# Splitting each 128-row matmul of a two-layer FFN into two 64-row matmuls on the two halves of the array

## The diff under test

Each matmul that contracted over 128 rows becomes two, one over rows 0 to 63 (LOW) and one over rows 64 to 127 (HIGH). For units 3 to 255 the new function `interleaved` issues 38 such half matmuls in alternation, LOW and HIGH always in different PSUM banks: 20 halves belong to the second product of unit u - 3 and 18 to the first product of unit u. The fifth pass of the first product, which had multiplied the 64 tail channels with a 128-row low weight, is now one 64-row matmul for each of the two banks; for this the low part of the tail weights takes one block of 128 columns (two half-height splits on GpSimd) and the high part of the tail channels is kept in a copy on the other 64 rows (`x1d`, `x2d`), which costs VectorE one more operation of 64 rows per chunk and layer. A new semaphore `s_row` keeps the two lists apart where one takes over a bank from the other. The first three units' first products and the last three units' second products keep their own functions. `ghi` and `glo` still have three buffers.

```diff
-    LAG = 2
-    NG = LAG + 1
+    LAG = 3
+    NG = 3
+    ROWS = 5
...
-    CONV_OPS = 2 * NTAP + 4
+    CONV_OPS = 2 * NTAP + 5
+    POOL_OPS = 5
+    X2_OPS = 4
...
-        wi = [sb(f"wi{l}", [P, NPAIR, 4, PW], F32R) for l in range(2)]
+        wi = [sb(f"wi{l}", [P, NPAIR, 3 * PW + P], F32R) for l in range(2)]
         wo = [sb(f"wo{l}", [P, 2 * NPAIR, 2 * D], F32R) for l in range(2)]
         x1 = sb("x1", [P, 2, 3, TOK], F32R)
         x2 = sb("x2", [P, GROUP, 3, TOK], F32R)
+        x1d = sb("x1d", [P, TOK], F32R)
+        x2d = sb("x2d", [P, GROUP // 2, TOK], F32R)
...
+        LOW, HIGH = slice(0, REST), slice(REST, P)
+        def hi_rows(c):
+            return HIGH if c % 2 else LOW
+        def lo_rows(c):
+            return LOW if c % 2 else HIGH
+        def x_of(l, c):
+            return x2[:, c % GROUP, :, :] if l else x1[:, c % 2, :, :]
+        def dup_of(l, c):
+            return x2d[:, c % GROUP // 2, :] if l else x1d[:, :]
...
-                eng.tensor_tensor(wi[l][:, j, 2:4, :].rearrange("p a n -> p (a n)"), stg_in(q),
-                                  wi[l][:, j, 0:2, :].rearrange("p a n -> p (a n)").bitcast(F32),
-                                  ALU.subtract).then_inc(s_wlo, 1)
+                eng.tensor_tensor(wi[l][:, j, 2 * PW:3 * PW], stg_in(q)[:, 0:PW],
+                                  wi[l][:, j, 0:PW].bitcast(F32), ALU.subtract).then_inc(s_wlo, 1)
+                for t, rows in enumerate((LOW, HIGH)):
+                    cols = slice(PW + t * P, PW + (t + 1) * P)
+                    if t:
+                        eng.wait_ge(s_wlo, POOL_OPS * q + 2)
+                    eng.tensor_tensor(wi[l][rows, j, 3 * PW:3 * PW + P], stg_in(q)[rows, cols],
+                                      wi[l][rows, j, cols].bitcast(F32), ALU.subtract).then_inc(s_wlo, 1)
                 eng.wait_ge(s_whi, 2 * q + 2)
+                eng.wait_ge(s_wlo, POOL_OPS * q + 3)
...
-                    xs = x1[:, c % 2, :, :]
+                    xs, xd = x_of(0, c), dup_of(0, c)
+                    high, low = hi_rows(c), lo_rows(c)
+                    r0, r1 = tstat[:, 4:5], tstat[:, 5:6]
                     if i == 2 * NTAP and c >= 2:
                         eng.wait_ge(s_hid, NPAIR * (stage_of(c - 2, 0) + 1))
                     eng.wait_ge(s_conv, done + i - 1)
-                    hi = xs[:, 2 * grp, :]
-                    r = tstat[:, 4 + grp:5 + grp]
-                    if k == NTAP:
-                        eng.tensor_scalar(hi, m, r, None, ALU.mult).then_inc(s_conv, 1)
-                    elif grp == 0:
-                        eng.scalar_tensor_tensor(xs[:, 1, :], m, r, hi.bitcast(F32), ALU.mult,
+                    if i == 2 * NTAP:
+                        eng.tensor_scalar(xs[:, 0, :], mix[:, 0, :], r0, None, ALU.mult).then_inc(s_conv, 1)
+                    elif i == 2 * NTAP + 1:
+                        eng.tensor_scalar(xd[low], mix[low, 1, :], r1[low], None, ALU.mult).then_inc(s_conv, 1)
+                    elif i == 2 * NTAP + 2:
+                        eng.scalar_tensor_tensor(xs[:, 1, :], mix[:, 0, :], r0, xs[:, 0, :].bitcast(F32), ALU.mult,
                                                  ALU.subtract).then_inc(s_conv, 1)
+                    elif i == 2 * NTAP + 3:
+                        eng.scalar_tensor_tensor(xs[low, 2, :], mix[low, 1, :], r1[low], xd[low].bitcast(F32),
+                                                 ALU.mult, ALU.subtract).then_inc(s_conv, 1)
                     else:
-                        eng.scalar_tensor_tensor(hi[REST:P], m[REST:P], r[REST:P], hi[REST:P].bitcast(F32),
-                                                 ALU.mult, ALU.subtract).then_inc(s_conv, 1)
+                        eng.tensor_scalar(xs[high, 2, :], mix[high, 1, :], r1[high], None, ALU.mult)\
+                           .then_inc(s_conv, 1)
...
-                a, xs = acc[s % 2], x2[:, chunk(s) % GROUP, :, :]
+                c = chunk(s)
+                a, xs, xd = acc[s % 2], x_of(1, c), dup_of(1, c)
+                high, low = hi_rows(c), lo_rows(c)
                 eng.wait_ge(s_first1, rank(s))
                 eng.tensor_tensor(xs[:, 1, :], a[:, 0, :], xs[:, 0, :].bitcast(F32), ALU.subtract)\
                    .then_inc(s_x2, 1)
                 eng.wait_ge(s_tail, s + 1)
-                eng.tensor_copy(xs[:, 2, :], tail[:, :]).then_inc(s_x2, 1)
-                eng.wait_ge(s_x2, 3 * rank(s) - 1)
-                eng.tensor_tensor(xs[REST:P, 2, :], tail[REST:P, :], xs[REST:P, 2, :].bitcast(F32),
-                                  ALU.subtract).then_inc(s_x2, 1)
+                eng.tensor_copy(xd[low], tail[low, :]).then_inc(s_x2, 1)
+                eng.tensor_copy(xs[high, 2, :], tail[high, :]).then_inc(s_x2, 1)
+                eng.wait_ge(s_x2, X2_OPS * rank(s) - 2)
+                eng.tensor_tensor(xs[low, 2, :], tail[low, :], xd[low].bitcast(F32), ALU.subtract)\
+                   .then_inc(s_x2, 1)
...
-            def first_matmul(u):
+            def input_ready(u):
                 s, j = divmod(u, NPAIR)
                 l, c = layer(s), chunk(s)
                 if j == 0:
@@ -483,7 +517,7 @@
                     elif l == 0:
                         eng.wait_ge(s_conv, conv_count(c, CONV_OPS))
                     else:
-                        eng.wait_ge(s_x2, 3 * (c + 1))
+                        eng.wait_ge(s_x2, X2_OPS * (c + 1))
                 if c == 0:
                     eng.wait_ge(s_whi, 2 * (l * NPAIR + j) + 1)
                 if u >= 2:
@@ -491,33 +525,47 @@
                         eng.wait_ge(s_elu, urank(u - 2))
                     else:
                         eng.wait_ge(s_fn, u - 1)
-                xs = x1[:, c % 2, :, :] if l == 0 else x2[:, c % GROUP, :, :]
-                w = wi[l]
-                plan = [(0, 0), (0, 1), (2, 0), (1, 2), (3, 2)]
+            def gate_ready(u):
+                s, j = divmod(u, NPAIR)
+                l, c = layer(s), chunk(s)
+                if j == 0 and s >= 2:
+                    acc_free(s - 2)
+                if c == 0:
+                    eng.wait_ge(s_wlo, POOL_OPS * (l * NPAIR + j + 1))
+                if l:
+                    eng.wait_ge(s_ghi2, urank(u))
+                else:
+                    eng.wait_ge(s_ghi1, urank(u))
+            def first_matmul(u):
+                s, j = divmod(u, NPAIR)
+                l, c = layer(s), chunk(s)
+                input_ready(u)
+                xs, xd, w = x_of(l, c), dup_of(l, c), wi[l]
+                hid_t = [hid[u % 2][:, t * TOK:(t + 1) * TOK] for t in range(2)]
+                plan = [(0, 0), (0, 1), (2, 0), (1, 2)]
                 for n, (wk, xk) in enumerate(plan):
                     if c == 0 and n == 2:
-                        eng.wait_ge(s_wlo, 3 * (l * NPAIR + j) + 1)
+                        eng.wait_ge(s_wlo, POOL_OPS * (l * NPAIR + j) + 1)
                     if u == 0 and n == 3:
                         eng.wait_ge(s_lo0, 2)
+                        eng.wait_ge(s_hi0, 3)
                     for t in range(2):
-                        last = eng.matmul(hid[u % 2][:, t * TOK:(t + 1) * TOK],
-                                          w[:, j, wk, t * P:(t + 1) * P], xs[:, xk, :],
-                                          start=n == 0, stop=n == len(plan) - 1)
+                        eng.matmul(hid_t[t], w[:, j, wk * PW + t * P:wk * PW + (t + 1) * P], xs[:, xk, :],
+                                   start=n == 0, stop=False)
+                if c == 0:
+                    eng.wait_ge(s_wlo, POOL_OPS * (l * NPAIR + j) + 3)
+                for t, rows in enumerate((LOW, HIGH)):
+                    mv = xs[rows, 2, :] if rows == hi_rows(c) else xd[rows]
+                    last = eng.matmul(hid_t[t], w[rows, j, 3 * PW:3 * PW + P], mv, start=False, stop=True)
                 last.then_inc(s_hid, 1)
             def second_matmul(u):
                 s, j = divmod(u, NPAIR)
                 l, c = layer(s), chunk(s)
                 a, w = acc[s % 2], wo[l]
-                if j == 0 and s >= 2:
-                    acc_free(s - 2)
-                if c == 0:
-                    eng.wait_ge(s_wlo, 3 * (l * NPAIR + j + 1))
-                if l:
-                    eng.wait_ge(s_ghi2, urank(u))
-                else:
-                    eng.wait_ge(s_ghi1, urank(u))
+                gate_ready(u)
...
+            def half_first(u, rows, t, n):
+                s, j = divmod(u, NPAIR)
+                l, c = layer(s), chunk(s)
+                xs, xd, w = x_of(l, c), dup_of(l, c), wi[l]
+                home = 0 if rows == LOW else 1
+                if c == 0 and n == 2:
+                    eng.wait_ge(s_wlo, POOL_OPS * (l * NPAIR + j) + 1)
+                if n == 4:
+                    if c == 0:
+                        eng.wait_ge(s_wlo, POOL_OPS * (l * NPAIR + j) + 3)
+                    wt = w[rows, j, 3 * PW:3 * PW + P]
```

(91 more changed lines are left out.)

## What the kernel has to compute

```python
x      = causal 7-tap mix over the sequence of x(2, 4096, 192); the taps are softmaxed per head
h1     = x.reshape(8192, 192) @ moe_w_in      # (192, 2048)
x2     = silu(h1) @ moe_w_out                 # (2048, 192)
h2     = x2 @ moe2_w_in
g2     = where(h2 > 0, h2, exp(min(h2, 0)) - 1)
out    = g2 @ moe2_w_out                      # (8192, 192), float32
```

## Baseline

| | before |
|---|---|
| time, median | 1193.97 us |
| span of the profiled execution | 1191.4 us |
| instructions in it | 12698 |
| TensorE matmul busy | 1167.8 us (98%), 5130 matmuls |
| TensorE weight load busy | 964.3 us (81%) |
| VectorE busy | 880.6 us (74%) |
| ScalarE busy | 454.8 us (38%) |
| GpSimd busy | 64.9 us (5%) |

### Profiler output for the unedited kernel

One profiled execution on the slowest core, in us unless ns is written; L12 is line 12 of the kernel. 1 busy time (PEld: TensorE's weight loads), 2 busy tenths in 40 slices (PEclk: granted clock), 3 DMA queues, 4 the chain that ended last, 5 costly groups with the idle time before them and its releaser, 6 DMA issues.

```text
span 1191.4 us, 12698 instructions
## 1 busy us (share of the span) xinstructions
PE 1167.8 (98%) x5130; PEld 964.3 (81%) x5130; DVE 880.6 (74%) x1023; ACT 454.8 (38%) x499; POOL 64.9 (5%) x57
## 2 busy tenths in 40 slices
PE   4999999999999999999999999999999999999998
PEld 3788888888888888888888888888888888888886
DVE  6999647679977745677997764676898775577676
ACT  5243334444423234444433232444443222354443
POOL 6444100000000000000000000000000000000000
PEclk8999999999999999999999999999999999999999
DMA  4321000000010000000100000000011000000000
GB/s 146 96 65 32 18 1 1 14 15 14 19 32 18 19 1 1 1 14 14 32 14 18 19 18 1 1 14 1 14 32 32 1 1 1 1 1 14 14 1 26
DMA packets 16843, 22.94 MB, mean 19 GB/s; under 512 B 1424, under 2 KB 9616, under 8 KB 16784
## 3 DMA queue, kind: packets, MB, share of 16 engines
q1 hardware_dynamic: 16784, 22.13, 6.2%
HBM read 15.83 MB, written 6.29 MB: 19 GB/s over the span
## 4 chain that ended last, share of the span: by engine, by line
PE 96%; DVE 3%; DMA 0%; issue 0%; ACT 0%; SPq 0%; ACTq 0%; DVEq 0%
PE hid L504 48%; PE acc L528 19%; PE acc L531 19%; PE acc L530 10%; DVE mix L375 1%; DVE mix L338 1%; DVE glo L429 1%; DMA xT<-x_rows 0%; DVE ghi L441 0%; DVE mix L371 0%; ACT ghi L291 0%; DVE mix L335 0%; DVE x L355 0%; DVE g L453 0%; ACT g L299 0%
## 5 line engine op out<-in xcount | busy, mean ns | idle before, releaser
L504 PE MATMUL hid<-x,wi 128*128 128x512 f32 x2560 | 623.1, 390 | 6.2 <-DVE x L355 6.2
L504 PEld LDWEIGHTS hid<-x,wi 128*128 128x128 f32 x2560 | 481.4, 188 | 106.8 <-DVE x L355 6.6
L299 ACT ACTIVATE g<-hid 128x1024 f32<-128x1024 f32 x256 | 263.4, 1029 | 712.0 <-PE hid L504 696.0
L429 DVE TENSOR_TENSOR glo<-g,ghi 128x1024 fp32r<-128x1024 f32 x256 | 319.1, 1247 | 31.7 <-ACT ghi L291 30.3
L441 DVE CAST ghi<-g 128x1024 fp32r<-128x1024 f32 x128 | 91.5, 714 | 150.5 <-ACT g L299 150.1
L528 PE MATMUL acc<-glo,wo 128*128 128x512 f32 x512 | 199.5, 390 | 2.5 <-DVE glo L429 2.5
L528 PE MATMUL acc<-ghi,wo 128*128 128x512 f32 x512 | 199.4, 390 | 1.2 <-ACT ghi L291 0.9
L531 PE MATMUL acc<-glo,wo 128*128 128x512 f32 x512 | 199.2, 389 | 0.0
L530 PE MATMUL acc<-ghi,wo 128*128 128x512 f32 x512 | 199.2, 389 | 0.0
L531 PE MATMUL acc<-ghi,wo 128*128 128x512 f32 x512 | 199.2, 389 | 0.0
L449 DVE TENSOR_SCALAR g<-g 128x1024 f32<-128x1024 f32 x128 | 88.7, 693 | 117.8 <-ACT g L299 117.2
(11 more groups left out here) (39 smaller groups left out, 212.6 us busy)
## 6 DMA issues: line engine op xcount, KB each, us to landing
xT<-x_rows SPq DMA_DIRECT2D x16, 518.0 KB, 4.2
stg<-w_in SPq DMA_DIRECT2D x16, 256.0 KB, 3.2
outT<-stg SPq DMA_DIRECT2D x16, 256.0 KB, 2.0
stg<-w_out SPq DMA_DIRECT2D x16, 192.0 KB, 3.3
outT<-tail SPq DMA_DIRECT2D x16, 128.0 KB, 2.3
tap<-tap_rows SPq DMA_DIRECT2D x1, 7.0 KB, 1.7
```

The costliest lines, as they stand in the source:

```text
L299: eng.activation(g[:, u % 2, :], hid[u % 2][:, :], fn).then_inc(s_fn, 1)
L429: eng.tensor_tensor(glo[:, u % NG, :], g[:, u % 2, :], ghi[:, u % NG, :].bitcast(F32), ALU.subtract).then_inc(s_glo, 1)
L504: last = eng.matmul(hid[u % 2][:, t * TOK:(t + 1) * TOK], w[:, j, wk, t * P:(t + 1) * P], xs[:, xk, :], start=n == 0, stop=n == len(plan) - 1)
```

## A guess before measuring

TensorE was taken to bound the kernel. 256 units of 19 pair slots (1104 us), plus 29 us start and end, 5 us VectorE waits and 1 us GpSimd, gave 1139 us; with 2.6 us for the median, 1141 us, range 1100 to 1180 us.

## Timing with the edit

Run time went down by 4.0%.

| | before | after |
|---|---|---|
| time, median | 1193.99 us | 1145.59 us |
| span of the profiled execution | 1191.4 us | 1143.7 us |
| instructions in it | 12698 | 22350 |
| TensorE matmul busy | 1167.8 us, 5130 matmuls | 1117.0 us, 9684 matmuls |
| TensorE weight load busy | 964.3 us | 1014.9 us |

Both kernels were timed in turn, four runs each. The ratio is 0.9596, with a 95% interval of 0.9582 to 0.9609: 4.0% faster.

What follows compares the result with a forecast made beforehand.

Steps and rivals of the forecast that it cites:

- The prediction's sum for the span: Whole kernel: 1104 us of pair slots, 29 us start and end, 5 us VectorE waits, 1 us GpSimd splits: 1139 us.
- the term for VectorE: Three heavy layer-2 stages: TensorE must wait for VectorE, 1 to 3 us each, 5 us together.
- The step from the span to the median: From the profiled span to the median time: 2.6 us more.
- The halves stream at once: TensorE: two half matmuls in different banks share a 0.227 us slot, 4.31 us per unit; otherwise about 2237 us.
- The range's low end: TensorE pairs nearer to 0.22 us, giving 1100 us.
- The loads stay hidden: TensorE weight loads: double in number, 0.19 us each, expected to stay hidden under the matmuls.
- The `s_row` waits are free: TensorE waits pointing at matmuls issued at least three slots (0.68 us) earlier, longer than 0.39 us in flight: no cost.
- Start and end: Outside the units' slots: 29 us kept from before, plus about 1 us at the start for heavier GpSimd splits.

## Afterwards

### Why the prediction was right, and which terms were mis-sized

The main cause of the 4.0% is one matmul slot of 20 that each unit no longer has (a unit is 256 hidden rows of one chunk, a stage 8 units, a slot the 0.2267 us from the start of one matmul of 512 columns to the next): 256 slots are 58.0 us, and 47.7 us of them arrived in the span. The fifth pass of the first product multiplies only 64 channels; it used two full matmuls before and uses two 64-row matmuls side by side now. With one redundant pair put back into every unit, everything else as changed, the kernel took 1196.68 us, 0.25% more than the 1193.88 us of the kernel before, and ordinary stages took 36.27 us in both. So halving, interleaving and the longer lag together gain nothing.

The prediction's sum for the span was 1139 us, and 1143.7 us came. Most of the gap, 3.7 us, is the term for VectorE. The step from the span to the median, put at 2.6 us, was 1.9 us.

**The halves stream at once.** The prediction hung the gain on this and had no row for it (faster had a chance of 0.82). The bet came true. A pair starts 0.01 us apart and the next pair 0.22 us later, and a stage of 152 pairs takes 34.45 us: 0.2267 us per pair, the distance of two full matmuls before (36.27 us for 160). The range's low end, with cheaper pairs, didn't come about.

**The loads stay hidden.** This too was expected without a row. Right: twice as many weight loads, each 0.184 us in the records, did not lengthen the slots.

**The `s_row` waits are free.** These are TensorE's waits for its own earlier matmuls. Right: ordinary stages are exactly 19 slots per unit long, with all those waits in them. They point at matmuls issued three slots or more earlier.

**VectorE's part was mis-sized: 5 us forecast, 8.7 us measured.** For the three layer-2 stages in which VectorE also mixes taps, 1 to 3 us each were forecast; 1.93 us each came. The mis-sized step is that only these were counted. The four stages that begin a run of layer 2 gave another 0.83 us each, though VectorE is busy in them for only 24.5 of 35.3 us. There the sum, two subtractions and two copies of the last layer-1 result, some 2.8 us in a row, hold up the subtraction that makes `glo` and, right behind it, the last step of the ELU. In one such unit TensorE takes up `glo` less than 0.1 us late, but its next weight load comes only when that step (over at 185.50 us) has freed the `hid` bank of the coming first product. The profile puts this load's wait down to no engine; that it is for the bank follows from the program and from the times:

```profile
184.29 1.21 DVE L487 SCALAR_TENSOR_TENSOR g<-hid,g 128x1024 f32<-128x1024 f32 x1
185.57 0.18 PEld L616 LDWEIGHTS acc<-glo,wo 64*128 64x128 f32 x1 [0.86 <-issue]
```

The busy share of a stage did not show this; the queue inside one unit did. Both groups of waits were tested by leaving VectorE work out. With the taps of three chunks cut from 512 columns to 8 the span fell from 1143.7 to 1138.5 us; with the splits at three of the four layer changes cut too it fell to 1136.2 us, and the fourth layer change, left whole, kept its wait.

The prediction's reason was that VectorE's work, with one split more, hardly fits into a shorter stage. The shorter stage is only part of it. With one redundant pair per unit put back the stages have their old length, yet the same seven stages still lose 4.0 us, where the kernel before loses nothing. The new order of issue wants the `hid` bank again 23 slots after its last matmul in place of 30 (by the program), so VectorE has less time for the ELU. VectorE also has one operation more per chunk and layer, and no run separates the two.

**Start and end.** About 1 us more was forecast for the slower GpSimd splits; start and end together grew by 1.6 us. That GpSimd caused it was not tested, and in the trace of the changed kernel one weight load waits 0.65 us for GpSimd and no matmul does. Another candidate, also not tested, is the change of matmul height: each of the first three units holds a 64-row pair among 128-row matmuls, which at 0.43 us for each such pair (see below) would be 1.3 us, an estimate.

**What the prediction did not ask: whether all matmuls had to be halved.** With only the dropped pass as two 64-row matmuls, and 128-row matmuls around it, a unit has the same 19 slots, but took 4.737 us in place of 4.307 us, and the kernel 1242.0 us, 4.0% slower than before. Each unit loses 0.43 us where the array goes from full matmuls to halves and back: the starts there lie 0.32, 0.43 and 0.34 us apart. The Trainium skill, page "TensorEngine Tiling (Array Packing)", section "Key Properties", says that a change of the tiling mode drains TensorE. The trace agrees as far as it goes: 0.43 us for a change and its way back, and at both the weight load starts together with its matmul instead of 0.23 us ahead of it. Of the two forms that were run, the dropped pass pays only with everything around it halved too.

**The lag of three units.** With the lag of before and everything else changed, the kernel took 1649.0 us: in a layer-2 unit the weight loads of the second product wait 2.5 us for the high part and 0.7 us for the low part, and the granted clock drops below 1.00. The interleaved order asks for the second product at the start of a unit, ahead of the first, and so needs the third unit of lag.

What stays open: why a slot takes 0.2267 us in both kernels, which no run varied, and whether two halves writing to one bank at the same time would cost anything, which was not tried.

### What to carry to other kernels

A 128-row matmul of which only 64 rows carry work can be packed two to a slot, at the full worth of the slot, if the matmuls around it are cut to 64 rows as well; alone among full matmuls it lost 0.43 us per unit here. The gain is the number of slots dropped, and nothing comes from the halving itself. When the bounding engine is shortened, or its order of issue changed, look for the next engine's bursts inside one unit and for how soon each buffer is wanted again, not only at the busy share per stage: here an engine at 70% of a stage still caused waits, and nearly half of the waits were there at the old stage length too.

### What the runs showed of the hardware that was not expected

The two halves take their matmuls from the stream of instructions on their own. With four LOW matmuls issued ahead of four HIGH ones, in place of alternation, ordinary stages still took 34.45 us and the kernel 1146.38 us in one run; starts in the order of issue would need at least 26 slots per unit, 5.9 us, a span near 1535 us, by an estimate from the slot of 0.2267 us.

The Trainium skill, page "TensorE: Matmul & The Clock Gate", section "The mechanism", says that matmuls start and end strictly in program order. Here their starts do not keep it across the two row groups, and the measurement decides.

A change from 128-row matmuls to one pair of 64-row matmuls and back cost 0.43 us, nearly two slots.
